# Row steps placed one by one, first MLP's weights split where they land and loaded from ScalarE's queue

**Trace summary.** The page is one execution under the profiler, slowest core; times in us unless marked ns, Lnnn a source line. Parts: engine busy times, 40 slices in busy tenths (PEclk is TensorE's granted clock), DMA queues, the critical chain, the costliest instruction groups (busy, mean ns, idle before and its releaser), DMA issues.

```text
span 1223.2 us, 15697 instructions
## 1 busy us (share of the span) xinstructions
PE 1111.5 (91%) x5878; PEld 970.7 (79%) x5878; DVE 536.2 (44%) x869; ACT 575.4 (47%) x847; POOL 1.2 (0%) x11
## 2 busy tenths in 40 slices
PE   0277969999998999999899999999999999999997
PEld 0277968878787887879788887888888888888886
DVE  6826564654647465554632343433322232232221
ACT  7425446474746647474733565523334233342312
POOL 0000000000000000000000000000000000000000
PEclk9958789898999989899999999999999999999998
DMA  4591336253360606254150223201010010100000
GB/s 172 128 288 33 111 58 169 71 124 116 53 168 26 168 36 157 74 94 122 46 139 4 78 78 94 62 1 53 1 51 0 0 51 0 52 0 0 26 1 27
DMA packets 66999, 89.65 MB, mean 73 GB/s; under 512 B 4241, under 2 KB 56977, under 8 KB 66961
## 3 DMA queue, kind: packets, MB, share of 16 engines
q1 hardware_dynamic: 66960, 89.18, 27.2%
HBM read 60.70 MB, written 28.46 MB: 73 GB/s over the span
## 4 chain that ended last, share of the span: by engine, by line
PE 75%; DVE 8%; ACT 7%; ACTq 3%; DMA 3%; issue 2%; DVEq 1%; SPq 1%
PE ps L907 46%; PE ps L1014 12%; PE ps L927 4%; PE ps L944 4%; PE ps L943 3%; PE ps L947 3%; DVE m L721 2%; DMA xt<-in_moe_w_out 1%; PE ps L929 1%; ACT m L481 1%; ACTq L543 1%; ACTq L480 1%; DVE act_lo L786 1%; DMA vring<-in_v_rows 1%; DVE t L728 1%
## 5 line engine op out<-in xcount | busy, mean ns | idle before, releaser
L817 DVE TENSOR_TENSOR act_b<-act_a,ps 128x512 f32<-128x512 f32 x72 | 49.5, 687 | 263.0 <-ACT act_a L598 262.8
L598 ACT ACTIVATE act_a<-ps 128x512 f32<-128x512 f32 x72 | 43.1, 598 | 243.3 <-PE ps L907 243.3
L786 DVE TENSOR_TENSOR act_lo<-act_b,act_hi 128x512 fp32r<-128x512 f32 x96 | 66.3, 691 | 177.0 <-ACT act_hi L551 175.2
L907 PE MATMUL ps<-act_hi,wo_hi 128*128 128x512 f32 x288 | 120.6, 419 | 4.6 <-DVE act_lo L786 4.6
L907 PE MATMUL ps<-x_hi,wi_hi 128*128 128x512 f32 x288 | 115.0, 399 | 1.2 <-ACT act_a L542 1.2
L907 PE MATMUL ps<-act_lo,wo_hi 128*128 128x512 f32 x288 | 114.4, 397 | 0.0
L907 PE MATMUL ps<-act_hi,wo_lo 128*128 128x512 f32 x288 | 114.1, 396 | 0.0
L907 PE MATMUL ps<-x_lo,wi_hi 128*128 128x512 f32 x288 | 113.7, 395 | 0.0
L907 PE MATMUL ps<-x_hi,wi_lo 128*128 128x512 f32 x288 | 113.6, 394 | 0.0
L542 ACT ACTIVATE act_a<-ps 128x512 f32<-128x512 f32 x96 | 56.8, 592 | 110.6 <-PE ps L907 110.6
L1014 PE MATMUL ps<-w_hi,act_lo 128*128 128x384 f32 x288 | 97.0, 337 | 0.0
(11 more groups left out here) (141 smaller groups left out, 2096.6 us busy)
## 6 DMA issues: line engine op xcount, KB each, us to landing
q_scr<-qst SPq DMA_DIRECT2D x24, 390.0 KB, 3.7
qring<-q_scr SPq DMA_DIRECT2D x48, 195.0 KB, 6.1
a<-in_a_rows SPq DMA_DIRECT2D x12, 768.0 KB, 5.9
qk<-in_qk_rows SPq DMA_DIRECT2D x12, 768.0 KB, 8.0
k_scr<-m SPq DMA_DIRECT2D x24, 384.0 KB, 4.1
kring<-k_scr SPq DMA_DIRECT2D x48, 192.0 KB, 6.3
vring<-in_v_rows SPq DMA_DIRECT2D x24, 192.0 KB, 6.6
x_dram<-xt SPq DMA_DIRECT2D x6, 768.0 KB, 3.3
```

What stands on the lines that cost most here:

```text
L598: act.activation(act_a[:], ps[:, ps_g + j % 2], ACT.Silu).then_inc(silu_done, 1)
L786: dve.tensor_tensor(act_lo[:, j % 2], act_b[:, j % 2], f32(act_hi[:, j % 2]), ALU.subtract).then_inc(g_ready, 1)
L817: dve.tensor_tensor(act_b[:, j % 2], act_a[:], ps[:, ps_v + j % 2], ALU.mult).then_inc(gated, 1)
L907: done = pe.matmul(out_ap, w_, x_, start=flags[0] and i == 0, stop=flags[1] and i == n - 1)
```

**Old kernel.**

- median of 3 executions: 1227.29 us (1221.08 to 1227.31)
- profiled execution, its span: 1224.93 us, 1223.2 us
- TensorE matmuls busy: 1111.5 us (91%)
- VectorE busy: 536.2 us (44%)
- ScalarE busy: 575.4 us (47%)
- mean granted clock of TensorE: 0.951

**Reference program.**

```python
scale = np.minimum(mag, 0.999) / (mag + 1e-06)      # mag = |a|, a complex, per head, step and d
for t in range(S):
    S_re, S_im = ar * S_re - ai * S_im + k[t] v[t]^T, ar * S_im + ai * S_re
    y[:, :, t] = np.einsum('bhd,bhde->bhe', q[:, :, t], S_re)
x = y.transpose(0, 2, 1, 3).reshape(B * S, H * D)
x = np.maximum(x @ w_in, 0.0) ** 2 @ w_out           # 384 -> 2048 -> 384
xn = x / np.sqrt(np.mean(x * x, -1) + 1e-06) * rms_g
out = (silu(xn @ w_gate) * (xn @ w_val)) @ w_out2    # 384 -> 1536 -> 384
```

**Patch.** The row steps, 7 per unit and shared by both engines, become 8 (ScalarE) and 11 (VectorE) with a place each, in half or quarter slots, and tables of their own for chunks 1 and 2. Rows of queries and of keys are announced, stored and awaited apart. A piece of the first MLP's weights lands where its lo part goes and is split there; all ten loads are issued by ScalarE. Chunk 0 is written out step by step on each engine, with a second set of PSUM banks, and x is split from PSUM or in two parts. Slots of attention change. The running product reads t in place of a, and the check of the angles is a step of its own.

```diff
-    st_1, e = put("st_1", [P, J * TB], F32, w_end)
-    st_2, e = put("st_2", [P, J * TB], F32, e)
-    assert e == at[0]
+    wi_in, _ = put("wi_in", [P, J, N1 * P], F32, w_in_at + 4 * J * N1 * P)
+    wo_in, _ = put("wo_in", [P, N1, M], F32, w_out_at + 4 * N1 * M)
     xt = new("xt", [P, J, TB])
...
+    def banks(n, g):
+        return (2, 3, 4) if isinstance(n, int) and n == 0 and g % 2 else (ps_s, ps_k, ps_y)
...
+    def turn_bank(n):
+        return 1 if isinstance(n, int) and n == 0 else ps_s
...
+    def ahead(n, gi):
+        return gi - 1 if isinstance(n, int) and n == 0 else gi
...
+    in_1, out_1 = pieces(w_in, wi_hi, wi_lo, 1, 1024, wi_in), pieces(w_out, wo_hi, wo_lo, 4, M, wo_in)
+    first = in_1[:J] + out_1[:2] + in_1[J:] + out_1[2:]
...
+    def staged(i):
+        _, tiles, step, _, _, landing = (first + second + third)[i]
+        if landing is not None:
+            return landing
...
     def load_piece(sp, i):
-        before = i - 3 if i < N_FIRST else i - 2 if i >= N_FIRST + 2 else -1
-        if before >= 0:
-            sp.wait_ge(w_lo, before + 1)
-        sp.dma_start(staged(i), (first + second + third)[i][0]).then_inc(w_staged[staging(i)[1]], 16)
+        if i >= N_FIRST + 2:
+            sp.wait_ge(w_lo, i - 1)
...
+    ACT_AT = [{"square": 5.5, "logs": 6.5, "inverse": 7.5, "damp": 7.5, "step": 8, "angle": 9, "sine": 11.25, "seed": 11.5},
+              {"square": 12.5, "logs": 13.5, "inverse": 13.5, "damp": 14.5, "step": 15.5, "angle": 15.5, "sine": 19.5, "seed": 20.25}]
...
+    DVE_AT = [{"add": 5.5, "ratio": 7.5, "log": 7.5, "decay": 8.25, "check": 9.5, "phase": 9.5, "turn": 10.5, "query": 11.5, "rows_q": 11.5, "invert": 11.5, "rows_k": 12.5},
+              {"add": 12.5, "ratio": 13.5, "log": 14.5, "decay": 15.5, "check": 15.5, "phase": 15.5, "turn": 18, "query": 19, "rows_q": 19.5, "invert": 20.5, "rows_k": 20.5}]
...
+    SK = [1, 3, 4, 7, 10, 11, 12, 13]
+    SK_1 = [5, 7, 8, 9, 10, 11, 12, 13]
+    SK_2 = [4, 5, 6, 7, 10, 11, 12, 13]
+    XT, XT_1, XT_2 = ([slots[GB * b + GB - 1] + 2 for b in range(B)] for slots in (SK, SK_1, SK_2))
...
+    FIRST_AT = {1: 4, 2: 5, 5: 6, 6: 7, 8: 8, 10: 9}
...
+    def store_queries(sp, n, u):
+        sp_wait(sp, queries_ready, U * n + u + 1)
+        ring_read(sp, n, u)
         for b in range(UB * u, UB * u + UB):
             tiles = slice(b % UB * J, b % UB * J + J)
-            sp.dma_start(q_scr[b].rearrange("p j c x -> p (j c x)"), qst[:, tiles].rearrange("p j c x -> p (j c x)")).then_inc(rows_out[b], 16)
+            sp.dma_start(q_scr[b].rearrange("p j c x -> p (j c x)"), qst[:, tiles].rearrange("p j c x -> p (j c x)")).then_inc(q_out[b], 16)
+    def store_keys(sp, n, u):
+        sp_wait(sp, rows_ready, U * n + u + 1)
+        for b in range(UB * u, UB * u + UB):
             sp.dma_start(k_scr[b].rearrange("c p j t -> p c (j t)"),
-                         m[u][:].rearrange("p c (b x) -> p b c x", b=UB)[:, b % UB]).then_inc(rows_out[b], 16)
...
+        if step == "logs":
             act.wait_ge(summed, i + 1)
-            rows_stored(act, n - 1, u)
             act.activation(t[:], t[:], ACT.Ln, bias=floor_a[:, 0:1])
             act.drain()
+        if step == "inverse":
+            rows_stored(act, k_out, n - 1, u)
             act.activation(mu[:], t[:], ACT.Exp, scale=-0.5).then_inc(inverted, 1)
             act.drain()
+        if step == "damp":
...
+        if step == "decay":
             dve.wait_ge(steps_ready, i + 1)
             for g in range(G):
                 to = slice(g * P, (g + 1) * P)
-                done = dve.tensor_tensor_scan(mu[:, 0, to], a[:, u, 0, to], zeros[:], 1.0, ALU.mult, ALU.add)
+                done = dve.tensor_tensor_scan(mu[:, 0, to], t[:, 0, to], zeros[:], 1.0, ALU.mult, ALU.add)
             done.then_inc(products, 1)
-        if step == 3:
+        if step == "check":
+            dve.tensor_tensor_reduce(mu[:, 1], a[:, u, 0], mu[:, 1], -1.0, worst[:, 0:1], ALU.mult, ALU.max, worst[:, 0:1])
+            dve.drain()
...
+    def act_split_x(act, n, b):
+        act.wait_ge(xt_ps, B * n + b + 1)
+        act.activation(x_hi[:, :, b * P:(b + 1) * P], ps[:, turn_bank(n), 0:M].rearrange("p (j t) -> p j t", t=P), ACT.Copy).then_inc(x_hi_ready, 1)
+    def act_split_xt(act, n):
+        act.wait_ge(h_ps, N1 * n)
+        act.activation(x_hi[:, :, 0:TB - P], xt[:, :, 0:TB - P], ACT.Copy).then_inc(x_hi_ready, B - 1)
...
+            SK, XT = attention_slots(n)
+            for j in range(N1):
+                act_hidden(act, n - 1, j)
+                for c, u, step in steps_at("ACT", j, n, chunks):
+                    act_unit(act, c, u, step)
                 if attend:
+                    if j in XT[:-1]:
+                        act_xt(act, n, XT.index(j))
                     if j - 1 in SK:
                         act_y(act, n, SK.index(j - 1))
-                    if j in XT:
-                        act_xt(act, n, XT.index(j))
+                for c, u, step in steps_at("ACT", j + 0.25, n, chunks):
+                    act_unit(act, c, u, step)
+                if attend:
                     if j in SK:
-                        act_keys(act, NG * n + SK.index(j), SK.index(j))
-                    if j == split_slot:
-                        act_split_x(act, n)
-                for c, u, s in unit_steps(j, n, chunks):
-                    act_unit(act, c, u, s)
+                        act_keys(act, n, SK.index(j))
+                    if j == N1 - 1:
+                        act_split_xt(act, n)
+                        act_split_x(act, n, B - 1)
...
+        for i in range(4):
+            load_piece(act, i)
+        steps(0, 0, "square", "logs", "inverse", "damp")
+        steps(0, 1, "square")
+        steps(0, 0, "step", "angle")
+        split_hi(act, 0)
+        split_hi(act, 1)
+        split_hi(act, 2)
+        steps(0, 0, "sine", "seed")
+        steps(0, 1, "logs", "inverse", "damp", "step", "angle")
...
+        steps(1, 0, "damp")
+        for i in range(4, N_FIRST):
+            load_piece(act, i)
+        split_hi(act, 3)
+        steps(1, 0, "step")
+        steps(1, 0, "angle")
...
-        pe.wait_ge(w_lo, N_FIRST)
-        with pe.Fori(1, CH) as n:
-            iteration(n, True, True)
-        iteration(CH, True, False)
+        pe_warm(pe, 36)
+        pe_scores(pe, 0, 0, 0)
+        pe_scores(pe, 0, 1, 0)
+        pe_outputs(pe, 0, 0)
...
+        pe.wait_ge(rows_ready, 2)
+        pe_warm(pe, 16)
+        pe_scores(pe, 0, 4, 0)
+        pe_scores(pe, 0, 5, 0)
```

More of the change, by code:

```diff
@@ L219, in fast_path, with pieces @@
     good_ready, good_ps, bad_ready = sem("good_ready"), sem("good_ps"), sem("bad_ready")
-    def pieces(w, hi, lo, tiles, step):
+    def pieces(w, hi, lo, tiles, step, landing=None):
         rows = w.rearrange("(k p) f -> p k f", p=P)
-        cols = rows.shape[2]
         found = []
-        for k in range(0, rows.shape[1], tiles):
-            for c in range(0, cols, step):
+        for c in range(0, rows.shape[2], step):
+            for k in range(0, rows.shape[1], tiles):
                 at_ = (slice(None), slice(k, k + tiles), slice(c, c + step))
-                found.append((rows[at_], tiles, step, hi[at_], lo[at_]))
+                found.append((rows[at_], tiles, step, hi[at_], lo[at_], None if landing is None else landing[at_]))
         return found
-    first = pieces(w_in, wi_hi, wi_lo, 1, 1024) + pieces(w_out, wo_hi, wo_lo, 4, M)
+    in_1, out_1 = pieces(w_in, wi_hi, wi_lo, 1, 1024, wi_in), pieces(w_out, wo_hi, wo_lo, 4, M, wo_in)
+    first = in_1[:J] + out_1[:2] + in_1[J:] + out_1[2:]
     second = pieces(w_gate, wg_hi, wg_lo, 1, 768) + pieces(w_val, wv_hi, wv_lo, 1, 768)
@@ L236, in fast_path @@
     N_FIRST, N_SECOND, N_THIRD = len(first), len(second), len(third)
-    def staging(i):
-        if i < N_FIRST:
-            return (st_1[:], xt[:].rearrange("p j t -> p (j t)"), st_2[:])[i % 3], i % 3
+    def staged(i):
+        _, tiles, step, _, _, landing = (first + second + third)[i]
+        if landing is not None:
+            return landing
         half, s = J * TB // 2, (i - N_FIRST) % 2
[L243 to L247, removed]
+        return wst[:, s * half:s * half + tiles * step].rearrange("p (k f) -> p k f", k=tiles)
@@ L273, in fast_path @@
[L273 to L288, removed]
@@ new lines, in attention_slots, with steps_at @@
+    def attention_slots(n):
+        if isinstance(n, int) and n <= 2:
+            return (SK_1, XT_1) if n == 1 else (SK_2, XT_2)
+        return SK, XT
+    def steps_at(engine, j, n, chunks):
+        found = []
+        for later in chunks:
+            c = n + later
+            first, second, rest = (ACT_AT_1, ACT_AT_2, ACT_AT) if engine == "ACT" else (DVE_AT_1, DVE_AT_2, DVE_AT)
+            table = rest if not isinstance(c, int) or c > 2 else first if c == 1 else second
+            for u in range(U):
+                found += [(c, u, s) for s, at_ in table[u].items() if at_ == j + N1 * (1 - later)]
```

(156 more changed lines are left out.)

224 lines of the change are left out of this document (128 added, 96 removed).

**Outcome.** The edit saved 6.2% of the run time.

The changed kernel takes 1146.11 us (median of 4, 1145.17 to 1147.85) against 1224.18 us of the kernel before on the same chip: ratio 0.9376, 95% interval 0.9318 to 0.9435. Its profiled execution has a span of 1144.0 us, 79.2 us less than the 1223.2 us of before, with a mean granted clock of 0.972 in place of 0.951.

What follows compares the result with a forecast made beforehand. TensorE was taken as bound by serial preparation for 165 us, then nearly saturated except in attention groups. 1227 less 38 (opening) and 28 (five iterations) gave 1161 us, 8 times in 10 within 1132 to 1190.

Steps and rivals of the forecast that it cites:

- that term: Five iterations with attention and MLP: steps placed one by one free the mask, recovering 60% of 47 us lost, 28 us.
- First rows 13 us earlier: Opening, chunk 0: TensorE's first work, which waits 49.3 us for row steps, was to get its first rows 13 us earlier.
- 16 us from the piece of w_out: Opening: a w_out piece arriving in xt, a buffer attention needs, would no longer hold attention back, saving 16 us.
- 5 us from the reordering of chunk 0: Opening: the reordering was to save 5 us before the first MLP, then starting at about 104 us.
- 5 us against, for ScalarE's loads: Opening stage: a cost of 5 us for six transfers issued by ScalarE and splits now between the MLP's slots.
- 9 us for the ring of iteration 1: Ring wait of 9.4 us was to go, since chunk 1's first group moves from slot 2 to slot 5.
- Sum of the opening: The opening stage, its gains less the 5 us against them, was to save about 38 us.
- The slower side: ScalarE's DMA issues stall, late w_out splits hold back the first iteration, more waits precede masks: about 1240 us; slower 0.04.

**Why the prediction was right, and where its steps were not.**

The forecast was 1161 us (1132 to 1190); the changed kernel took 1146.1 us, 78.1 us less than the kernel before, where 66 were forecast.

- **Main cause.** More than half of the gain, 44.5 us of the 79.2 between the two profiles, lies in four iterations of attention and MLP, and comes from where the steps stand in VectorE's list. Before, a phase step of 5.7 us stood ahead of the mask that TensorE needed, twice an iteration; TensorE idled up to 2.5 us each time (19.8 us in nine waits, one of them in chunk 0) and then ran for 3 to 10 us at the lower clock level. With that step cut in two in the kernel before, the second half and the steps behind it a slot later, and nothing else of the change, it took 1183.1 us in place of 1224.3. With the old whole slots put back in the changed kernel, for three of the iterations, it took 1162.3 us in place of 1146.1.
- **Size of that term: too small.** The prediction put the loss of gaps and clock in the iterations at 47 us (20 idle, 27 clock) and counted on 60% of it, 28 us, without a reason for the 60%. The loss was well sized; the factor was not. 44.5 us came back: idle time fell from 21.6 to 0.1 us and the same products ran 23.0 us shorter, as the granted clock stayed at 1.00. This is the main miss, 16.5 us.
- **First rows 13 us earlier: nearly right.** TensorE's first wait fell from 49.3 to 33.4 us, by 15.9. The prediction gave no parts of its 13 us; of the edits that it named, the weight splits that move behind the first rows bear on it. By the trace they are the smaller part: ahead of unit 0's last key rows VectorE spent 11.3 us on unit 1's steps in the kernel before, 3.4 us on lo parts and 1.1 us waiting for a hi part, and nothing of this in the changed kernel. This is read from the two lists; no run isolates it. Four table loads fewer on ScalarE did not help: with unit 1's logarithm step moved to avoid them, the first wait of the kernel before was 52.7 us.
- **16 us from the piece of w_out: right size, wrong mechanism.** The prediction said that the piece held attention by occupying its buffer. With the pieces landing in places of their own, and no wait for another piece, the kernel before took 1223.7 us in place of 1224.3, and the transfer still took 16.7 us. Only when all ten loads were also issued at the start did the first MLP begin 16.4 us earlier, and the kernel took 1213.3 us. A late transfer, and a split that stood ahead of attention in ScalarE's list, made the wait.
- **5 us from the reordering of chunk 0: too small.** Finishing unit 1's rows before attending to unit 0 cost the changed kernel 11.4 us (1157.5 us), and one set of banks in place of two cost 5.7 us (1151.8 us).
- **5 us against, for ScalarE's loads: too small, and for another reason.** Issuing takes ScalarE 3.2 us. What costs is that the six transfers run beside the ring that TensorE waits for next: it took 15.1 us, and TensorE idled 4.5 us for it and worked at the lower clock from 79.4 to 113.5 us. With SyncE issuing all ten loads, six of them behind that ring, the kernel took 1130.1 us, 16 us less; with ScalarE issuing those six 50 us earlier, 1132.3 us. This part of the change made it slower, and the other gains hid that.
- **9 us for the ring of iteration 1: the wait went, the time did not.** The wait of 9.4 us fell to 1.4. But lo parts of the weights, now split between the first MLP's slots, made TensorE wait 7.1 us in iteration 1, where it had waited for none; so the iteration became only 1.9 us shorter. The prediction had 5 us for this and for ScalarE's loads together.
- **Sum of the opening.** 38 us were forecast, 33.7 + 1.9 = 35.6 us measured. The parts above do not add up to it, as each was measured with the others present, or absent; errors in both directions met, so that the sum came out well is in part luck. The first MLP was forecast to start at 104 us, 34 us ahead of 137.5 us, when x was ready; but before it started only at 144.3 us, and now at 110.6 us.
- **The slower side.** Its way to a longer time was late splits that hold back the first iteration, and more waits before the masks. These waits did not multiply. The fear of the splits was about the right stretch: in iteration 1, which now holds six of them, TensorE is idle for 9.2 us, and it is still 15 us longer than the others.

The Trainium skill's page "DMA: Bandwidth & Descriptors", in its section on issuing engines not being separate DMA queues, says that transfers issued by different engines interleave on the same 16 DMA engines, so that a second issuing engine saves only the time of issue. The runs here agree: the ring beside ScalarE's six pieces took 15.1 us, and no ring took over 9.6 us when it stood ahead of them in one queue, or over 10.0 us when ScalarE had issued them 50 us earlier.

The Trainium skill's page "TensorE: Matmul & The Clock Gate" describes, in its section "HAM oscillation — how this bites in real kernels", work that waits for data again and again and restarts at the lower clock each time. The trace of the kernel before agrees, with seven waits for the mask, of up to 2.5 us, and a clock of 0.94 to 0.97 in iterations 2 to 5; here, though, the wait was for another engine's list and not for a transfer.

**What to carry to other kernels.**

Where one engine is nearly saturated, look at what the engines that feed it do just before the short operations it waits for: cutting one 5.7 us step in two was worth 41 us of 1224 here, because gaps of some 2 us were paid again in the clock. From these runs, count such a gap at two to three times its length (21.5 us of gaps came with 23.0 us of slower products, and one gap of 1.9 us with a loss of 5.3); nearly all of it came back here when the gaps closed, and not 60%. A second issuing engine did not keep the transfers apart: issue bulk loads where the DMA engines are idle, or behind the small transfer that is needed next, and check the change part by part, as a part that costs 16 us can hide in one that gains 78.

**What the runs showed of the hardware that was not expected.**

A gap of 1.86 us in an otherwise saturated stretch was followed by 6.8 us at the lower clock level (1.2 GHz), and an iteration with it took 5.3 us more. In the kernel with the phase step cut in two, waits of 1.1 and 0.3 us an iteration brought no fall of the clock. In the opening of the changed kernel, among small attention products, the clock fell behind a gap of 1.15 us.

From 60 to 72.6 us of the changed kernel the granted clock was 0.50 although TensorE was busy for 12.18 of 12.60 us, with small attention products; this stretch of 17.1 us at the lower level had begun behind a gap of 3.9 us, and it ended during 16 warm-up products of 128x128 that began at 70.4 us. The iterations, most of whose time goes to products of 512 columns, stood at 1.00 for 388 us. No run separates the size of the products from the gaps between them. With 26 warm-up products put into the 3.9 us gap, in the kernel with SyncE's loads, the stretch shrank from 17.1 to 6.8 us.
